# Output stage of a fused attention and mixture kernel: another order of work on every engine, and output stores of 2, 2, 4, 4, 4, 4, 2, 1 and 1 tiles

### What is the reference?

```python
x = _moe_ref(x=_attn_ref(...).reshape(3072, 384), phi, w1, w2)   # slots, experts, combine
...
skip_score = x @ w_skip
do_compute = skip_score > 0
out = x.copy()
xc = x[do_compute]
logits = xc @ w_gate
e_idx = np.argmax(logits, axis=1)
gate_w = probs[np.arange(len(xc)), e_idx]
for e in range(E):
    mask = e_idx == e
    h = np.maximum(xc[mask] @ w1[e], 0.0)
    y[mask] = gate_w[mask, None] * (h @ w2[e])
out[do_compute] = xc + y
```

### What does the change do?

The order of nearly every step behind the first mixture changes, on all engines. VectorE runs both halves of the routing before its first copy, and takes five tiles of x (8, 12, 16, 19, 20) in place of four. The count and the table move from the middle of the last stage to the time before it, and their PSUM areas to another bank. ScalarE takes the high part of the later hidden groups behind the scaled tile and not ahead of it. The expert's second weights are asked for after the second third of its first weights, not after the first. The stores take 2, 2, 4, 4, 4, 4, 2, 1 and 1 tiles.

```diff
-    U_G, U_ROWS, U_PICK = (7, 9, 11), 13, 18
-    COUNTED = 3
-    STORES = TILES // 2 + 1
+    STORES = (2, 2, 4, 4, 4, 4, 2, 1, 1)
...
-            return u not in (8, 13, 19, 22)
+            return u not in (8, 12, 16, 19, 20)
...
-        total_ps = bank[4][0:1, SMALL + 2 * FT:SMALL + 2 * FT + REP]
-        count_ps = bank[5][0:1, 0:TILES * E]
+        total_ps = bank[7][0:1, NF - REP:NF]
+        count_ps = bank[7][0:1, NF - REP - TILES * E:NF - REP]
...
                     sp.dma_start(w1e[:, k], w1b_e[k]).then_inc(w1e_in[k], 16)
-                sp.wait_ge(w1e_in[0], fixed(ne * 16 + 16))
+                sp.wait_ge(w1e_in[1], fixed(ne * 16 + 16))
...
-            for u in range(0, TILES, 2):
-                for w in (u, u + 1):
+            u = 0
+            for size in STORES:
+                for w in range(u, u + size):
                     sp.wait_ge(*((y_pool, evacuated[w][1]) if by_pool(w) else evacuated[w]))
-                    if u == TILES - 2:
-                        store(w, 1)
-                if u < TILES - 2:
-                    store(u, 2)
+                store(u, size)
+                u += size
...
             pool.tensor_tensor(gate[:], routed[:], bcast(rs1[:], 2, E), ALU.mult).then_inc(gate_ready, 1)
+            pool.wait_ge(near_ready, 1)
+            settle(pool.tensor_scalar(exp_any[:], near[:], 0.5, None, ALU.is_gt))
+            settle(pool.tensor_tensor(exp_any[:], exp_any[:], closed[:], ALU.mult))
+            settle(pool.tensor_tensor(exp_index[:], exp_any[:], index[:], ALU.mult))
+            pool.tensor_scalar(exp_flag[:, 0:E], exp_any[:], 0.5, None, ALU.is_gt).then_inc(indexed, 1)
...
-                if u == COUNTED * GT + GT - 1:
-                    pool.wait_ge(near_ready, 1)
...
             route(0)
+            route(1)
             take_x2(by_vector[0])
-            route(1)
-            take_x2(by_vector[1])
...
             find_mixed(0)
+            rank_mixed(0)
             pick_next(0)
-            most_mixed(0)
             dve.wait_ge(gate_sum, 4)
             dve.reciprocal(rs1[:], rs1[:]).then_inc(gate_sum, 1)
-            take_g_part(0)
+            take_x2(by_vector[1])
+            most_mixed(0)
+            take_count()
+            count_items(0, 0.0)
             pick_over(0)
             take_x2(by_vector[2])
+            take_g_part(0)
+            take_x2(by_vector[3])
             low_of_g(0)
-            take_x2(by_vector[3])
+            take_x2(by_vector[4])
+            low_of_m(0)
+            low_of_h(0, 0)
             low_of_w(0)
-            low_of_h(0, 0)
-            low_of_m(0)
             low_of_h(1, 0)
...
-                if g == COUNTED:
-                    take_count()
-                    count_items(0, 0.0)
...
-            copies_of_x2(0, U_G[1])
+            copies_of_x2(0, 8)
             act.wait_ge(route_shift, 2)
             act.activation(ra[:], ra[:], ACT.Exp).then_inc(route_exp, 1)
-            copies_of_x2(U_G[1], U_G[2])
+            rows_of_g(0)
+            copies_of_x2(8, 15)
+            linear_part(0)
             act.wait_ge(first_known, 1)
             e_first = load_first_expert(act)
-            rows_of_g(0)
-            copies_of_x2(U_G[2], U_PICK)
-            linear_part(0)
-            copies_of_x2(U_PICK, 20)
+            copies_of_x2(15, 19)
+            gates_of(e_first)
             high_of_g(0)
-            copies_of_x2(20, TILES)
+            high_of_m(0)
+            high_of_h(0, 0)
             high_of_w(0)
-            high_of_h(0, 0)
-            high_of_m(0)
-            gates_of(e_first)
+            copies_of_x2(21, TILES)
             high_of_h(1, 0)
             high_of_h(2, 0)
...
-                    if u == g * GT and g + 3 < GROUPS:
+                    if u == g * GT + 3 and g + 3 < GROUPS:
                         high_of_h(g + 3, 0)
...
-            first_outputs(U_EARLY, U_G[0])
             for k in range(KD):
+                first_outputs(U_EARLY + k, U_EARLY + k + 1)
                 product_g(0, [k])
-                if k < KD - 1:
-                    first_outputs(U_G[k], U_G[k + 1])
-            first_outputs(U_G[KD - 1], U_ROWS)
+            first_outputs(8, 12)
             columns_of_g(0)
-            first_outputs(U_ROWS, 15)
+            count()
             offsets(0)
+            first_outputs(12, 15)
             linear_part(0)
+            first_outputs(15, 19)
+            pe.wait_ge(near_ready, 1)
             picked_g(0, 0)
-            first_outputs(15, U_PICK)
+            first_outputs(19, 20)
             picked_w(0, 0)
             columns_of_picked(0)
-            picked_w(0, 1)
-            first_outputs(U_PICK, 20)
+            linear_rows(0)
+            first_outputs(20, 21)
             pe.wait_ge(g4_ready, 1)
             hidden(0, 0)
-            linear_rows(0)
+            picked_w(0, 1)
+            first_outputs(21, 22)
             hidden(1, 0)
-            first_outputs(20, TILES)
+            first_outputs(22, TILES)
             pe.wait_ge(m4_ready, 1)
             hidden(2, 0)
...
-                if g == COUNTED - 1:
-                    count()
```

More of the change, by code:

```diff
@@ L601, in _ @@
             load_expert(load_first_expert(sp), 0)
-            for u in range(0, TILES, 2):
-                for w in (u, u + 1):
+            u = 0
+            for size in STORES:
+                for w in range(u, u + size):
                     sp.wait_ge(*((y_pool, evacuated[w][1]) if by_pool(w) else evacuated[w]))
-                    if u == TILES - 2:
-                        store(w, 1)
-                if u < TILES - 2:
-                    store(u, 2)
+                store(u, size)
+                u += size
             ni = routed_work(sp, expert, item)
-            sp.wait_ge(stored, fixed(ni * (16 * TILES) - 16 * (TILES - STORES)))
+            sp.wait_ge(stored, fixed(ni * (16 * TILES) - 16 * (TILES - len(STORES))))
             sp.sem_inc(finished, 1)
@@ L1009, in find_mixed, with rank_mixed @@
                 found_next(dve.tensor_tensor(g_mean2[:], g_sum[:], g_sum[:], ALU.mult), at + 2)
+                dve.wait_ge(stats_done, 2 * ne + 2)
+                dve.scalar_tensor_tensor(out=mixed[:], in0=norms_ps, scalar=1e-30, in1=g_mean2[:], op0=ALU.add, op1=ALU.is_ge).then_inc(row_ready, 1)
                 dve.wait_ge(positive_ready, ne + 1)
                 dve.tensor_scalar(gts[:, :, SLOTS:GW], positive[:].unsqueeze(2), -2.0, 1.0, ALU.mult, ALU.add).then_inc(sign_ready, 1)
-                dve.wait_ge(stats_done, 2 * ne + 2)
-                dve.scalar_tensor_tensor(out=mixed[:], in0=norms_ps, scalar=1e-30, in1=g_mean2[:], op0=ALU.add, op1=ALU.is_ge).then_inc(row_ready, 1)
+            def rank_mixed(ne):
                 dve.wait_ge(row_ready, ne + 1)
-                dve.wait_ge(off_done, ne + 1)
-                found_next(dve.scalar_tensor_tensor(out=rank1[:], in0=mixed[:], scalar=0.5, in1=off_ps, op0=ALU.mult, op1=ALU.add), at + 3)
+                dve.wait_ge(off_done, 2 * ne + 1)
+                found_next(dve.scalar_tensor_tensor(out=rank1[:], in0=mixed[:], scalar=0.5, in1=off_ps, op0=ALU.mult, op1=ALU.add), ne * FOUND + 3)
             def pick_next(n):
@@ L1028, in most_mixed @@
             def most_mixed(ne):
+                dve.wait_ge(off_done, 2 * ne + 2)
                 found_next(dve.tensor_reduce(most[:], total_ps, AX, ALU.max), ne * FOUND + 4)
@@ L1105, in expert @@
                 find_mixed(ne)
+                rank_mixed(ne)
                 dve.wait_ge(columns_ready, ne + 1)
@@ L1118, in item @@
                 dve.wait_ge(gate_of_ready, 1)
-                dve.wait_ge(stored, ni * (16 * TILES) - 16 * (TILES - STORES))
+                dve.wait_ge(stored, ni * (16 * TILES) - 16 * (TILES - len(STORES)))
                 for g in range(GROUPS):
@@ L1721, in offsets @@
                     pe.matmul(off_ps, upper[:], bcast(mixed[:, h * REP:(h + 1) * REP], 1, 2), start=(h == 0), stop=False, skip_group_check=True)
-                pe.matmul(off_ps[:, REP:FT], ident[:], mixed[:, 0:REP], start=False, stop=True, skip_group_check=True)
+                pe.matmul(off_ps[:, REP:FT], ident[:], mixed[:, 0:REP], start=False, stop=True, skip_group_check=True).then_inc(off_done, 1)
                 for h in range(2):
```

### Where does the old version spend its time?

One profiled execution on the slowest core, in us unless ns is written; L12 is line 12 of the kernel. 1 busy time (PEld: TensorE's weight loads), 2 busy tenths in 40 slices (PEclk: granted clock), 3 DMA queues, 4 the chain that ended last, 5 costly groups with the idle time before them and its releaser, 6 DMA issues.

```text
span 214.5 us, 6654 instructions
## 1 busy us (share of the span) xinstructions
PE 196.2 (91%) x2593; PEld 145.4 (68%) x2594; DVE 152.0 (71%) x375; ACT 62.7 (29%) x145; POOL 81.0 (38%) x132
## 2 busy tenths in 40 slices
PE   6998999999999999999999999998999997849980
PEld 6987777888888878788877764434355844338770
DVE  3859999879779887988797643785371654248791
ACT  0311223133222222322322461142031472463410
POOL 2259936644645454664230300376020022001350
PEclk9999999999999999999999999999999999799997
DMA  5999989989787989789959999999300492002886
GB/s 139 271 247 238 285 226 318 234 268 262 246 257 202 312 207 276 202 269 281 311 170 395 409 359 428 429 431 420 151 3 0 176 333 80 0 2 73 288 315 214
DMA packets 22737, 52.17 MB, mean 243 GB/s; under 512 B 4656, under 2 KB 14384, under 8 KB 21680
## 3 DMA queue, kind: packets, MB, share of 16 engines
q1 hardware_dynamic: 19248, 46.47, 65.3%
q10 hardware_dynamic: 3456, 5.25, 9.0%
HBM read 46.99 MB, written 4.72 MB: 241 GB/s over the span
## 4 chain that ended last, share of the span: by engine, by line
PE 73%; DVE 11%; issue 4%; SPq 3%; DMA 3%; ACT 2%; DVEq 0%; ACTq 0%
PE ps L1443 11%; PE ps L1385 9%; PE ps L1466 6%; PE ps L1405 6%; PE ps L1594 5%; PE ps L1613 5%; PE ps L1474 4%; PE ps L1455 4%; PE ps L1419 3%; DMA raw<-rT 3%; DVE x L1067 3%; PE ps L1484 2%; PE ps L1675 2%; SPq L479 2%; PE ps L1531 2%
## 5 line engine op out<-in xcount | busy, mean ns | idle before, releaser
L646 POOL TENSOR_TENSOR kt<-raw,dec_k 128x512 f32<-128x512 f32 x23 | 36.3, 1576 | 37.7 <-PE ps L1385 25.6
L832 DVE TENSOR_TENSOR at<-ps,mask 128x1024 f32<-128x1024 f32 x24 | 29.2, 1216 | 1.4 <-PE ps L1385 1.4
L1149 ACT ACTIVATE xt<-ps 128x384 f32<-128x384 f32 x24 | 11.7, 491 | 61.2 <-PE ps L1474 43.3
L1385 PE MATMUL ps<-rt,kt 48*128 48x128 f32 x384 | 27.9, 285 | 1.0 <-DVE at L832 1.0
L638 POOL TENSOR_TENSOR ks<-kn,dec_n 128x384 f32<-128x384 f32 x20 | 22.0, 1100 | 13.5 <-PE ps L1455 11.9
L1385 PEld LDWEIGHTS ps<-rt,kt 48*128 48x128 f32 x384 | 23.3, 187 | 5.0 <-issue 3.6
L1443 PE MATMUL ps<-at,vn 128*64 128x128 f32 x384 | 26.3, 279 | 0.0
L1443 PEld LDWEIGHTS ps<-at,vn 128*64 128x64 f32 x384 | 20.5, 136 | 4.7 <-issue 4.5
L813 DVE TENSOR_TENSOR rt<-raw,dec_r 128x512 f32<-128x512 f32 x24 | 17.9, 745 | 2.7 <-DMA raw<-rT 2.4
L1142 ACT ACTIVATE yt<-ps 128x512 f32<-128x512 f32 x24 | 14.3, 598 | 15.6 <-PE ps L1443 15.6
L835 DVE TENSOR_TENSOR rk<-raw 128x512 f32<-128x512 f32 x24 | 17.8, 742 | 0.3 <-PE ps L1419 0.3
(11 more groups left out here) (255 smaller groups left out, 334.7 us busy)
## 6 DMA issues: line engine op xcount, KB each, us to landing
w_first<-w1a SPq DMA_DIRECT2D x8, 768.0 KB, 6.6
w_first<-w2a SPq DMA_DIRECT2D x8, 768.0 KB, 6.6
a_slot<-w1a SPq DMA_DIRECT2D x4, 1536.0 KB, 15.0
x_slot<-w2a SPq DMA_DIRECT2D x3, 1536.0 KB, 14.0
out<-x SPq DMA_DIRECT2D x11, 384.0 KB, 3.2
kn<-k_nat SPq DMA_DIRECT2D x20, 192.0 KB, 5.4
vn<-v_nat SPq DMA_DIRECT2D x20, 192.0 KB, 5.7
raw<-kT ACTq DMA_DIRECT2D x20, 96.0 KB, 3.4
```

What stands on the lines that cost most here:

```text
L646: pool.tensor_tensor(kt[b % 2][:], k_raw[b], dec_k[:], ALU.mult).then_inc(kt_ready, 1)
L832: dve.tensor_tensor(at[i][:], scores.rearrange("p (h c) -> p h c", c=C), bcast(mask[:], 1, H), ALU.mult).then_inc(at_ready, 1)
L1385: last = pe.matmul(scores[:, (h * PAIRS + q) * C:(h * PAIRS + q + 1) * C], kt[i][rows, q, :], rt[i][rows, q, :], start=True, stop=True, sk ...
```

### How long did it take before?

| | before |
|---|---|
| median of 3 runs | 216.31 us (215.92 to 216.56) |
| profiled execution: its time, its span | 216.27 us, 214.5 us |
| TensorE busy in the span | 196.2 us (91%) |
| VectorE busy | 152.0 us (71%) |
| ScalarE busy | 62.7 us (29%) |
| GpSimd busy | 81.0 us (38%) |
| stores of the output | 11 of 384 KB and 2 of 192 KB, 3.2 and 3.5 us from issue to landing |

### Faster or slower?

New time over old: 0.967, so faster.

| | before | after |
|---|---|---|
| median of 4 runs | 216.44 us (215.92 to 218.42) | 210.08 us (208.81 to 212.77) |
| ratio after to before, 95% interval | | 0.967 (0.956 to 0.978) |
| profiled execution: its time, its span | 216.27 us, 214.5 us | 208.81 us, 206.9 us |

The ratio leaves out disturbed runs, so it is not the quotient of the medians; 0.967 of 216.3 us is 7.1 us less. The two profiles differ by 7.6 us of span, of which 0.36 us lies ahead of the changed code: the last step of the routing's first half, which writes `routed`, begins at 171.79 us before and at 171.43 us after.

A forecast was written before the change was run, and what follows sets the result against it. Small steps hopping between TensorE, VectorE and ScalarE set the time, with VectorE and DMA nearly full in the last stage. 216.3 - 3.0 - 1.7 + 0.4 = 212.0 us, put at 211.6 for earlier hops; range 209.0 to 214.3 us.

The forecast's parts named there:

- Faster, 211.6 us, 209.0 to 214.3.: Whole kernel: predicted 211.6 us, between 209.0 and 214.3 us, with chance 0.91 of being faster by over 0.3%.
- All of the work ahead of the last stage: 3.0 us.: Before the last stage: earlier routing, later steps and `m4` together save 3.0 us, so the last stage starts that much earlier.
- the idle time for `m4`: TensorE before the last stage: `m4` no longer last in the queues, so its idle 3.03 us shrinks to about 1.5 us.
- The second half of the routing 1.9 us earlier, the later steps about 1.5 us.: Before the last stage: without x copies ahead, routing's second half comes some 1.9 us earlier, steps from `positive` about 1.5 us.
- In the last stage 1.7 us, 1.1 for the count and 0.6 for the scaled tile.: Last stage: the count leaving VectorE saves 1.1 us; ScalarE's new order cuts TensorE's scaled-tile waits by about 0.6 us.
- Stores of four cost 0.4 us.: End of the last stage: stores of four start later, giving 0.4 us back as a longer drain behind the last addition.
- The count and the extra tile ahead of the stage cost nothing on the path.: VectorE before the last stage: the extra tile and the count placed there add no time on the path.
- The forecast's way to a slower kernel: TensorE waits for count and copies, the last stage starts no earlier, drain costs over 1.7 us: 217.3 us; slower chance 0.05.

### Why was the prediction right in its way and time, and where its sizes were off?

The main cause: ahead of the last stage TensorE stood in pauses behind small steps that were late because less urgent work was queued ahead of them. The two large ones were 1.4 us for the sign and mixing steps behind `positive` and 3.0 us for `m4`, whose steps hold the PSUM bank of the third hidden product and which the output products behind it read. The change ends both, and with them the fall of TensorE's clock behind the first. With `m4` put back behind the other steps the changed kernel took 215.86 us (0.995 of before, against 0.967). With VectorE's two copies put back ahead of the routing's second half and of `positive` it took 214.52 us (0.988), but this edit delayed `positive` 2.8 us more than the kernel before does, so it overstates that part. Either order made alone in the kernel before gave 0.983 (0.972 to 0.994, early routing) and 0.985 (0.978 to 0.991, early `m4`), and 1.5 and 2.6 us less in the profiles. Counted from the first half of the routing, the profiled executions have 42.7 us before and 35.5 us after; the 7.2 us are:

| part | us | shown by |
|---|---|---|
| early order, up to the first hidden product | -3.4 | 15.9 to 12.5; with that order alone in the kernel before 12.7 |
| m4 early, from there to the first addition | -2.1 | 6.3 to 4.2; with that alone 4.1 |
| m4 early, inside the last stage | -1.1 | 15.5 to 14.5 with that alone |
| count and ScalarE's order in the last stage | -1.8 | 14.5 with the old last stage in the changed kernel, 12.6 without |
| stores of four, the drain (the stores that land behind the last addition) | +1.2 | 5.0 to 6.2; with pairs in the changed kernel 5.2 |

The rows are stretches of one execution, and each names a trace with nearly the same length there. They are not what each edit gains by itself: the early routing alone gave 3.2 us ahead of the first hidden product and lost 1.5 us of it behind, where the clock fell at the wait for `m4` that was left; the early `m4` alone moved 0.6 us ahead of the first hidden product.

Step by step:

- *Faster, 211.6 us, 209.0 to 214.3.* Right in way and range; the median was 210.08 us, the ratio gives 209.2, only 0.2 us above the lower end. The forecast had the gain 1.5 to 2.4 us too small. That it was no more is in part luck: two gains were put too small, by 2.5 and 1.2 us, and one cost too, by 0.8 us.
- *All of the work ahead of the last stage: 3.0 us.* The mechanism was right, the term was mis-sized: it measured 5.5 us (22.2 to 16.7 us up to the first addition). Two things were missing. First, the idle time for `m4`, 3.03 us, was said to shrink to 1.5 us and shrank to nothing. Second, the clock: the profile of before already showed it, a granted clock of 0.66 of full from 180 to 185 us right behind a stretch in which TensorE was busy 2.3 of 4 us, and no term of the sum had it. The products there that have the same work before and after took 0.29 + 0.14 + 0.54 + 0.41 = 1.4 us longer before: the 16 products of `lin` with `wx` 1.99 against 1.70 us, the 16 of `pick` with `gts` 0.47 against 0.33, three x tiles 1.33 against 0.79, eight of `pick` with `wx` 1.26 against 0.85. In the kernel before with the early order alone the clock stayed full there, and 1.8 us more were saved than the 1.3 us by which `positive` came earlier. The Trainium skill, "TensorE: Matmul & The Clock Gate", Part 1, says that the clock has a half and a full level, 1.2 and 2.4 GHz, and that idleness lowers it and activity restores it; the traces agree, with windows of 0.50 (182 to 184 us in the kernel before) and of 1.00.
- *The second half of the routing 1.9 us earlier, the later steps about 1.5 us.* Right for the routing, whose second half starts 2.0 us earlier counted from the first; too small for the steps from `positive`, which come 2.3 us earlier.
- *In the last stage 1.7 us, 1.1 for the count and 0.6 for the scaled tile.* Right for what it named: putting the count and ScalarE's old order back together cost 1.8 us in the trace (12.6 to 14.5 us); in the times it cost 1.1 points of the ratio, within the intervals. The stage still shrank by 2.9 us, since it also gained 1.1 us from the early `m4`, which the forecast left ahead of the stage.
- *Stores of four cost 0.4 us.* Right in kind, mis-sized: the drain is 6.07 to 6.20 us in the four kernels that have them and 5.00 to 5.17 us in the four with pairs, about 1.0 us. They start later and leave the DMA engines 0.40 to 0.75 busy from 189 to 195 us, the opening of the stage, which the drain has to make up.
- *The count and the extra tile ahead of the stage cost nothing on the path.* No trace has a wait for either: after the change TensorE's only waits from 172 to 201 us were 0.2 us for a copy and 0.2 us for a load. It wasn't tried by itself. The forecast's way to a slower kernel, 217.3 us by TensorE waiting for the count and for copies, thus had nothing behind it but the longer drain.

What stays open: the load of the expert's second weights, asked for later than before, now stands on the path. TensorE waited for it 0.2 us in the profile of the changed kernel and 0.8 to 1.1 us in three of its variants. Whether an earlier request gives that back wasn't tried. The sizes above come from single profiled executions; the ratios carry intervals of about one point to either side, so the order of the parts by size is not settled by the times alone.

### What carries over to other kernels?

In a chain of small steps over several engines, look in each in-order queue for work that nobody waits for yet and that stands ahead of a step that TensorE waits for. Count the time such work waits itself: here a copy of 0.56 us on VectorE had first stood 1.71 us for its tile from TensorE, and the second half of the routing stood behind both. Price a pause of TensorE twice: by its own length, and by the slower clock that may follow in the stretch behind it. Where transfers have to drain behind the compute, give them out as soon as there is work for the DMA engines; larger stores that wait for their last tile move time into the drain.

### What did the hardware show that was not expected?

The same pause did not always cost the clock. TensorE waited 3.0 us for `m4` in the kernel before and in two of the experiments. Before, the windows from 188 us on kept a granted clock of 1.00; with the early order alone the window from 188 to 192 us had 0.62, and with `m4` put back in the changed kernel 192 to 196 us had 0.71. With the early order alone the last stage was 1.0 us longer than before (16.50 against 15.54 us). With `m4` put back it was 14.82 us long, where an estimate without the clock's fall gives about 13.7: 12.64 us and the 1.1 us that the early `m4` alone saved there. That the clock makes these differences is the likely reading and was not tried by itself. Why it fell in two kernels and not in the third stays open. One thing differs: in the kernel before it had been low from 181 to 185 us and had just risen, in the other two it had been full from 172 us up to the wait.
